# Row maxima of two query tiles by one reduction over a two-bank buffer

### Which function is being tuned?

```python
def _attn_ref(q, k, v):
    B, H, S, D = q.shape                      # 4, 8, 1152, 64
    q_pool = q.reshape(B, H, S // 2, 2, D).mean(axis=3)
    scores = 1.0 / np.sqrt(D) * np.matmul(q_pool, k.transpose(0, 1, 3, 2))
    scores = scores - np.max(scores, axis=-1, keepdims=True)
    attn = np.exp(scores)
    attn = attn / (np.sum(attn, axis=-1, keepdims=True) + 1e-09)
    return np.matmul(attn, v)

def _moe_ref(x, w_in, w_out, g_ln):           # x 2304 x 512, w_in 512 x 1024, w_out 1024 x 512
    h = x @ w_in
    e = np.exp(h - np.max(h, axis=-1, keepdims=True))
    solu = h * (e / (np.sum(e, axis=-1, keepdims=True) + 1e-09))
    mu, var = np.mean(solu, axis=-1, keepdims=True), np.var(solu, axis=-1, keepdims=True)
    return ((solu - mu) / np.sqrt(var + 1e-06) * g_ln) @ w_out
```

### What does the change do?

The two one-bank buffers `smax_ps` become one buffer of two banks. The products of two query tiles go into its two banks, and one `reduce_max` over both gives two values, 7 instructions instead of 14 a head. The semaphores count pairs. Pair o now waits until the reduction of pair o-1 is done, in the first head for that of pair o-2, since that one uses the two banks of `st_ps[1]` in turn with `smax_ps`. The lists of all four engines are put in a new order.

```diff
--- before.py
+++ after.py
@@ -52,7 +52,7 @@
     NCH = KT // CH
     CW = CH * P
     KH = KT * P // 2
-    MAXIMA = NCH * FULL + 2
+    MAXIMA = NCH * FULL // 2 + 1
     XW = D + 1
     VW = 2 * D + 1
     V_TOP = 4096.0
@@ -148,7 +148,7 @@
         denom = sb("denom", [P, FULL], fp32, attn)
         rdenom = sb("rdenom", [P, QT], fp32, attn)
         tr_ps = pb("tr_ps", [P, 512], attn)
-        smax_ps = [pb(f"smax_ps{r}", [P, 512], attn) for r in range(2)]
+        smax_ps = pb("smax_ps", [P, 2, 512], attn)
         st_ps = [pb(f"st_ps{r}", [P, 2, 512], attn) for r in range(2)]
         pv_ps = pb("pv_ps", [P, 512], attn)
         attn.close()
@@ -293,15 +293,16 @@
 
             return st_ps[0][:, c - 1, :] if first_pair(m) and c > 0 else tr_ps
 
-        def maxima_bank(m, o):
-
-            if first_pair(m):
-                return (smax_ps[0], smax_ps[1], st_ps[1][:, 0, :], st_ps[1][:, 1, :])[o % 4]
-            return smax_ps[(MAXIMA * m.j + o) % 2]
-
-        def maxima_tile(o):
-
-            return (o // FULL, o % FULL) if o < NCH * FULL else (o - NCH * FULL, FULL)
+        def maxima_banks(m, o):
+
+            return st_ps[1] if first_pair(m) and o % 2 == 1 else smax_ps
+
+        def maxima_tiles(o):
+
+            if o == MAXIMA - 1:
+                return ((0, FULL), (1, FULL))
+            c, j = o // (FULL // 2), 2 * (o % (FULL // 2))
+            return ((c, j), (c, j + 1))
 
         def scores_of(n, t):
             return st_ps[(KT * n.j + t) % 2][:, :, 0:QH]
@@ -538,16 +539,16 @@
             def step(n):
 
                 low_part(n - 1, 2)
+                begin_projections(n + 1, 0)
                 low_part(n - 1, 3)
                 split_v(n)
                 split_k(n + 3)
+                begin_projections(n + 1, 1)
                 low_part(n, 0)
+                low_part(n, 1)
+                begin_projections(n, 2)
                 if n.j % 2 == 0:
                     split_q(n + 4)
-                begin_projections(n + 1, 0)
-                low_part(n, 1)
-                begin_projections(n + 1, 1)
-                begin_projections(n, 2)
 
             attention(pool, step)
 
@@ -674,17 +675,20 @@
 
             def step(n):
 
+                if n.j % 2 == 1:
+                    place_q(n + 3, 1)
+                exp_high(n + 1, 0)
                 exp_full(n + 1, 0)
+                exp_high(n + 1, 1)
                 begin_projections(n, 0)
                 begin_projections(n, 10)
-                if n.j % 2 == 1:
-                    place_q(n + 3, 1)
-                exp_high(n + 1, 1)
+                begin_projections(n, 11)
                 exp_full(n + 1, 1)
                 if n.j % 2 == 1:
                     place_q(n + 3, 2)
                 exp_high(n + 1, 2)
                 exp_full(n + 1, 2)
+                begin_projections(n, 2)
                 exp_high(n + 1, 3)
                 exp_full(n + 1, 3)
                 exp_high(n + 1, 4)
@@ -692,22 +696,19 @@
                 place_k(n + 3, 0)
                 exp_high(n + 1, 5)
                 exp_full(n + 1, 5)
+                begin_projections(n, 1)
                 place_k(n + 3, 1)
                 exp_high(n + 1, 6)
                 exp_full(n + 1, 6)
+                exp_high(n + 1, 7)
                 move_first_maxima(n + 2)
-                exp_high(n + 1, 7)
-                begin_projections(n, 11)
-                begin_projections(n, 2)
                 exp_full(n + 1, 7)
+                begin_projections(n, 12)
                 place_k(n + 3, 2)
                 exp_high(n + 1, 8)
-                begin_projections(n, 1)
-                begin_projections(n, 12)
                 exp_full(n + 1, 8)
                 if n.j % 2 == 0:
                     place_q(n + 4, 0)
-                exp_high(n + 2, 0)
                 begin_projections(n, 13)
 
             attention(act, step)
@@ -808,11 +809,13 @@
 
                 if not m.within(0, HEADS):
                     return
-                c, j = maxima_tile(o)
-                wide = CW if j < FULL else KH // 2
+                c, j = maxima_tiles(o)[0]
                 dve.wait_ge(smax_scored, m.count(lambda h: MAXIMA * h + o + 1))
-                nc.vector.reduce_max(chunk_max[:, m.j % 2, j, c:c + 1],
-                                     maxima_bank(m, o)[:, 0:wide], AX.X).then_inc(smax_reduced, 1)
+                if j < FULL:
+                    wide, found = CW, chunk_max[:, m.j % 2, j:j + 2, c]
+                else:
+                    wide, found = KH // 2, chunk_max[:, m.j % 2, FULL, 0:2]
+                nc.vector.reduce_max(found, maxima_banks(m, o)[:, :, 0:wide], AX.X).then_inc(smax_reduced, 1)
 
             def finish_max(m):
 
@@ -955,44 +958,37 @@
             def step(n):
 
                 begin_projections(n, 6)
+                reduce_scores(n + 2, 2)
+                begin_projections(n, 2)
                 low_part(n + 1, 0)
-                reduce_scores(n + 2, 7)
-                reduce_scores(n + 2, 8)
-                begin_projections(n, 2)
+                reduce_scores(n + 2, 3)
+                reduce_scores(n + 2, 4)
                 begin_projections(n, 7)
-                row_vmax(n + 2)
                 begin_projections(n, 10)
-                reduce_scores(n + 2, 9)
-                reduce_scores(n + 2, 10)
+                begin_projections(n, 8)
                 low_part(n + 1, 2)
-                begin_projections(n, 8)
-                reduce_scores(n + 2, 11)
-                reduce_scores(n + 2, 12)
+                reduce_scores(n + 2, 5)
                 begin_projections(n, 11)
                 low_part(n + 1, 4)
+                reduce_scores(n + 2, 6)
+                finish_max(n + 2)
                 begin_projections(n, 9)
-                reduce_scores(n + 2, 13)
-                finish_max(n + 2)
+                begin_projections(n, 3)
+                row_vmax(n + 2)
                 reduce_scores(n + 3, 0)
-                begin_projections(n, 3)
                 begin_projections(n, 4)
+                low_part(n + 1, 6)
+                begin_projections(n, 12)
                 reduce_scores(n + 3, 1)
-                begin_projections(n, 12)
-                reduce_scores(n + 3, 2)
-                low_part(n + 1, 6)
-                reduce_scores(n + 3, 3)
-                reduce_scores(n + 3, 4)
                 begin_projections(n, 13)
                 scale_of_v(n + 2)
                 begin_projections(n, 14)
+                low_part(n + 1, 8)
                 begin_projections(n, 15)
-                reduce_scores(n + 3, 5)
                 begin_projections(n, 16)
-                low_part(n + 1, 8)
                 begin_projections(n, 17)
                 normalize(n)
                 begin_projections(n + 1, 5)
-                reduce_scores(n + 3, 6)
 
             attention(dve, step)
 
@@ -1092,10 +1088,9 @@
 
                 if not m.within(0, HEADS):
                     return
-                c, j = maxima_tile(o)
-                if j == 0:
-                    pe.wait_ge(k_placed, m.count(lambda h: NCH * h + c + 1))
-                if o == NCH * FULL:
+                if o < MAXIMA - 1 and maxima_tiles(o)[0][1] == 0:
+                    pe.wait_ge(k_placed, m.count(lambda h: NCH * h + maxima_tiles(o)[0][0] + 1))
+                if o == MAXIMA - 1:
                     pe.wait_ge(k_paired[m.j % 2], m.count(lambda h: 32 * (h // 2 + 1)))
                     pe.wait_ge(q_paired[m.j // 2 % 2], m.count(lambda h: 32 * (h // 4 + 1)))
                 if o == 0:
@@ -1107,17 +1102,18 @@
 
                         pe.wait_ge(q_doubled[m.j // 2 % 2], m.count(lambda h: 16 * (h // 4 + h // 2 % 2)))
                 if first_pair(m):
-                    if o >= 4:
-                        pe.wait_ge(smax_reduced, o - 3)
+                    if o >= 2:
+                        pe.wait_ge(smax_reduced, o - 1)
                 else:
-                    pe.wait_ge(smax_reduced, m.count(lambda h: MAXIMA * h + o - 1))
-                if j < FULL:
-                    keys = kT_both[m.j % 2][:, c * CW:(c + 1) * CW]
-                else:
-                    keys = k_pair[:, m.j % 2, c * KH // 2:(c + 1) * KH // 2]
-                nc.tensor.matmul(maxima_bank(m, o)[:, 0:CW if j < FULL else KH // 2],
-                                 qT_max[:, m.j % UH, j * P:(j + 1) * P], keys,
-                                 start=True, stop=True).then_inc(smax_scored, 1)
+                    pe.wait_ge(smax_reduced, m.count(lambda h: MAXIMA * h + o))
+                for b, (c, j) in enumerate(maxima_tiles(o)):
+                    if j < FULL:
+                        keys = kT_both[m.j % 2][:, c * CW:(c + 1) * CW]
+                    else:
+                        keys = k_pair[:, m.j % 2, c * KH // 2:(c + 1) * KH // 2]
+                    last = nc.tensor.matmul(maxima_banks(m, o)[:, b, 0:CW if j < FULL else KH // 2],
```

(49 more changed lines are left out.)

### What did one profiled run look like?

The page is one execution under the profiler, slowest core; times in us unless marked ns, Lnnn a source line. Parts: engine busy times, 40 slices in busy tenths (PEclk is TensorE's granted clock), DMA queues, the critical chain, the costliest instruction groups (busy, mean ns, idle before and its releaser), DMA issues.

```text
span 715.3 us, 20756 instructions
## 1 busy us (share of the span) xinstructions
PE 667.8 (93%) x7176; PEld 586.6 (82%) x7176; DVE 570.6 (80%) x1152; ACT 463.1 (65%) x842; POOL 408.4 (57%) x375
## 2 busy tenths in 40 slices
PE   4699999899999999999999999878999999999997
PEld 3588988789889889898898898767888888888876
DVE  8699988989999999999999988867656565567553
ACT  2488888789889888898898898663222222323412
POOL 5489898798898998988988975721100101010000
PEclk9799999999999999999999999999999999999999
DMA  5666665576566566656676743421010101001002
GB/s 177 158 141 134 149 134 135 122 146 156 120 142 153 139 126 152 146 119 150 166 176 164 169 94 63 124 51 31 16 31 15 29 15 29 15 18 27 15 16 44
DMA packets 92100, 71.61 MB, mean 100 GB/s; under 512 B 67872, under 2 KB 67872, under 8 KB 92064
## 3 DMA queue, kind: packets, MB, share of 16 engines
q1 hardware_dynamic: 91840, 71.12, 44.3%
q10 hardware_dynamic: 224, 0.00, 0.0%
HBM read 32.51 MB, written 4.72 MB: 52 GB/s over the span
## 4 chain that ended last, share of the span: by engine, by line
PE 68%; DVE 17%; issue 5%; ACT 3%; DMA 3%; SPq 2%; DVEq 1%; POOL 0%; ACTq 0%
PE h_ps L1201 13%; PE y_ps L1315 12%; PE st_ps L1141 9%; PE smax_ps L1118 7%; PE st_ps L1142 7%; DVE chunk_max L814 6%; PE pv_ps L1166 4%; DVE p_low L844 4%; PE pv_ps L1171 4%; PE pv_ps L1167 3%; DVE p_low L840 3%; PE zt_ps L1302 2%; SPq L345 2%; DMA qT<-neg_max 2%; PE tr_ps L1072 2%
## 5 line engine op out<-in xcount | busy, mean ns | idle before, releaser
L814 DVE TENSOR_REDUCE chunk_max<-smax_ps 128x1 f32<-128x384 f32 (+1 forms) x442 | 228.6, 536 | 24.2 <-PE smax_ps L1118 22.3
L607 ACT ACTIVATE p_high<-st_ps 128x576 f16<-128x576 f32 x288 | 188.0, 653 | 55.8 <-PE st_ps L1142 52.7
L503 POOL TENSOR_TENSOR p_low<-p_pool,p_high 128x576 f16<-128x576 f32 x128 | 177.2, 1397 | 49.2 <-ACT p_pool L627 46.3
L1166 PE MATMUL pv_ps<-v_parts,p_high 128*128 128x65 f16 x1440 | 149.2, 194 | 3.4 <-DVE x_all L880 2.3
L1167 PE MATMUL pv_ps<-v_parts,p_high 128*128 128x64 f16 x1440 | 147.3, 193 | 0.0
L1166 PEld LDWEIGHTS pv_ps<-v_parts,p_high 128*128 128x128 f16 x1440 | 123.5, 98 | 17.8 <-issue 4.0
L524 POOL TENSOR_TENSOR rstd<-spread,neg_half 128x1 f32<-128x1 f32 x18 | 9.9, 551 | 208.9 <-DVE spread L908 208.9
L1167 PEld LDWEIGHTS pv_ps<-v_parts,p_high 128*128 128x128 f16 x1440 | 126.5, 98 | 0.0
L1171 PE MATMUL pv_ps<-v_parts,p_low 128*128 128x65 f16 x1152 | 124.6, 194 | 0.0
L1171 PEld LDWEIGHTS pv_ps<-v_parts,p_low 128*128 128x128 f16 x1152 | 106.9, 97 | 0.0
L1141 PE MATMUL st_ps<-qT,odd_kT 128*128 128x288 f32 x288 | 89.3, 323 | 12.0 <-DVE p_low L844 8.2
(11 more groups left out here) (119 smaller groups left out, 1563.7 us busy)
## 6 DMA issues: line engine op xcount, KB each, us to landing
k_raw<-in_k SPq DMA_DIRECT2D x32, 288.0 KB, 3.4
q_raw<-in_q SPq DMA_DIRECT2D x16, 576.0 KB, 4.3
v_raw<-in_v SPq DMA_DIRECT2D x32, 288.0 KB, 2.9
qT<-qT SPq DMA_DIRECT2D x16, 288.0 KB, 3.7
even_kT<-even_kT SPq DMA_DIRECT2D x16, 288.0 KB, 3.3
k_pair<-even_kT SPq DMA_DIRECT2D x32, 144.0 KB, 3.7
odd_kT<-odd_kT SPq DMA_DIRECT2D x16, 288.0 KB, 3.3
k_pair<-odd_kT SPq DMA_DIRECT2D x32, 144.0 KB, 3.5
```

The lines of the kernel that those rows point to most:

```text
L503: nc.gpsimd.tensor_tensor(low_of(r, t), p_pool[:, s, :], high_of(r, t), ALU.subtract).then_inc(pool_low, 1)
L607: nc.scalar.activation(high_of(r, t).rearrange("p (g c) -> p g c", g=2), scores_of(n, t), ACT.Exp, scale=SM_SCALE)
L814: nc.vector.reduce_max(chunk_max[:, m.j % 2, j, c:c + 1], maxima_bank(m, o)[:, 0:wide], AX.X).then_inc(smax_reduced, 1)
L1166: nc.tensor.matmul(sums, high, v_parts[:, r, t, D:VW], start=(t == 0), stop=False)
```

### How fast was the old version?

| | |
|---|---|
| time, median of 2 runs | 718.31 us (716.85 to 719.76) |
| the profiled execution | 717.36 us, its span 715.3 us |
| busy, share of the span: PE | 667.8 us, 93% |
| DVE | 570.6 us, 80% |
| ACT | 463.1 us, 65% |
| POOL | 408.4 us, 57% |
| chain that ended last, by engine | PE 68%, DVE 17%, issue 5%, ACT 3%, DMA 3% |
| mean granted clock of TensorE | 0.988 |

### Did it help?

The edit cost 1.5% of the run time.

The changed kernel takes 729.87 us (median of 2 runs, 727.29 to 732.45), against 718.31 us before: a ratio of 1.0148, 95% interval 1.0101 to 1.0196. It is slower by 1.5%; the medians are 11.6 us apart. The profiled execution has a span of 730.3 us, before 715.3 us.

What follows compares the result with a forecast made beforehand. TensorE was taken to bound the heads, VectorE close behind. Old stalls of 0.75 less a new 0.65 us a head gave 3 us, plus 1 us at the start: 718 - 4 = 714 us, range 698 to 733.

Steps and rivals of the forecast that it cites:

- VectorE has less to do: In the heads, seven fixed costs a head fall away on VectorE: 0.3 to 0.8 us a head less.
- The projections are unchanged: The projections, 255 us with no maxima in them, were taken as unchanged.
- The stall for the remainder goes: In the heads, TensorE's weight loads no longer wait for a remainder, 0.51 us in the one head read.
- A stall for the reduction takes its place: In each head, pair 3 waits 0.5 to 1 us for pair 2's reduction; 0.65 us was charged.
- TensorE's stalls of before become gain: In the heads, at most TensorE's stalls, 0.75 us a head, can go: 32 x 0.75 = 24 us.

### Why was the prediction wrong?

The prediction was 714 us, slightly faster, and the measured time is 729.87 us, slower by 1.5%. It lies in the range that was given, 698 to 733 us, but on the other side of no change.

- **VectorE has less to do (held).** The prediction had 0.3 to 0.8 us a head less (with its own 1.01 us for two reductions and 0.98 us for a wide one the low end is 0.2). With the order and all else kept, fourteen narrow reductions kept VectorE busy on the maxima for 52.87 us of 100, and seven wide ones for 49.13 us (both in the new order, the wide ones with each pair in a bank of its own and two banks in turn), 3.7 us in 7.2 heads, 0.5 us a head.
- **The projections are unchanged (held).** From the last head's maxima to the end it is 260.0 us before and 260.1 us after.
- **The stall for the remainder goes (right for the changed kernel, but only moved).** TensorE's weight loads waited for it 10.7 us in 340 us of heads before, and 0.8 us in the changed kernel. With the pairs in two buffers it is back at 7.4 us, and at 7.8 us with the copy done by a reduction as well. So the wait for the reduction had stood in front of it; VectorE's saving had not removed it.
- **A stall for the reduction takes its place (right in kind and place, too dear).** The prediction saw it come at pair 3, behind the remainder and the normalization, and charged 0.5 to 1 us a head for the single buffer. The trace of the changed kernel shows it there, 0.56 us in one head, but not in every head. With each pair in one bank and the two banks used in turn, and all else the same (the copy done by a reduction in both), the time fell from 722.4 to 716.6 us: the single buffer costs 5.8 us, 0.18 us a head, not 0.65. (That kernel leaves out the maximum of the first query tile of each pair, which its partner's product overwrites; number, size and duration of the instructions stay.)
- **TensorE's stalls of before become gain (failed).** This is the step that gave the wrong sign. The prediction set 0.75 us a head, 24 us in all, read from the stalls of one head (over 340 us the same two waits of the weight loads come to 14.4 us, 0.59 us a head), against 0.65 us for the new stall, and kept 3 us. But with the new stall taken away and the copy done by a reduction, the wide reduction still took 0.9979 (0.9957 to 1.0000) of the time before: of the 24 us about 3 at most arrived (0.0043 x 718), though VectorE was busy for 4.7 us in a hundred less. In the place of the old stalls TensorE waited at the scores, for ScalarE (weight loads: 9.7 us in 340 us, before 4.4), for the DMA of the maxima (9.8, before 4.1), and still for the remainders (7.8, before 10.7). The removal of the waits that show was taken for the removal of their time.
- **A held-up copy (not foreseen).** The sum had no term for VectorE being held by GpSimd. In the changed kernel's timing the copy of two values on 64 partitions that joins the two halves of a head's last query tile meets a GpSimd instruction in five heads and takes over 1 us instead of 0.17. Doing it by a reduction, which took 0.15 us in all 32 heads, brought the changed kernel from 729.9 to 722.4 us, 7.5 us. The same edit in the kernel before changed nothing (ratio 1.0004).

The slowdown of the changed kernel has two causes, then. The wide reduction holds both banks of the only buffer, so that products and reductions no longer overlap (5.8 us). And in the timing of the wide reduction in the new order the copy behind the last reduction is caught by GpSimd, with one buffer or two (7.5 us). Together that is 13.3 us, from 729.9 to 716.6 us when both are undone. Taken in the other order the two come out alike: 5.2 us for the two buffers (729.9 to 724.7) and then 8.1 us for the copy (724.7 to 716.6), the latter between two kernels with the same granted clock in every stretch looked at. The figures that start from the changed kernel are the weaker ones: it has two runs, 5 us apart, and in its trace the clock was 0.98 between 30 and 200 us, against 1.00 with the copy done by a reduction. In the last twenty heads, where the clock was 1.00 in all the kernels (180 to 455 us), the traces say the same with smaller sizes: 285.3 us in the changed kernel, 280.3 with the copy done by a reduction, 282.3 with two buffers, 276.9 with both, and 276.3 before. That is 5.0 to 5.4 us for the copy and 3.1 to 3.4 us for the buffer, of the 9.1 us that those heads lost. The new order by itself is no cause. With narrow reductions it took 716.7 us, and the wide reduction in the old order took 754.5 us, 25 us more than in the new.

Still open: why the copy is caught in one head of four and not in two (GpSimd's extra work for the queries comes every second head). The traces show what comes before it: in all seven heads behind 190 us in which the copy took over 1 us, four of the changed kernel and three of the one with two buffers, the remainder that VectorE takes from exponentials in SBUF shortly before took 1.68 to 1.88 us, and 0.75 to 1.47 us in the other heads; GpSimd was taking remainders at that time. Such a long remainder also stays in one head of four when the copy is done by a reduction, and that head takes 14.5 us instead of 13.8. No run removed it. Open too is what sets the pace of 13.8 us a head once both causes are gone.

### What carries over to other kernels?

Before merging two instructions over two buffers into one, write down for each buffer when it is given back, not only what the merged instruction saves: half a microsecond a head saved on VectorE bought almost nothing here, and the lost second buffer cost 6 us. A stall that disappears from the list of waits may only stand behind another one; look whether it is back when that one is taken away. A tiny VectorE copy between SBUF places can take as long as the GpSimd instruction it meets; where it stands at the end of a chain that others wait for, do it in a form that GpSimd doesn't hold up (here a reduction over one element), and look at its longest duration, not at its mean. When a reordering comes with a change of instruction, run the order alone and the instruction alone: here the order alone cost nothing, and the instruction alone 5%, part of which may be held copies and a lower clock.

### What did the runs show of the hardware?

- A copy of two values on 64 partitions took 1.04 to 1.27 us instead of 0.17 us when a GpSimd `tensor_tensor` had started before it, and ended within 0.03 us of that instruction's end (ten copies, in three kernels). The same values moved by a reduction over one element took 0.15 us, also where they lay wholly under such an instruction (four times in the changed kernel with this edit).
- The cost of such a hold-up is larger than the hold-up: about 0.9 us held made 1.8 us more in four heads of the kernel with two buffers (57.05 against 55.24 us). In the next head a VectorE `tensor_tensor` of 128x576 with both inputs in SBUF then overlapped GpSimd's next one and took 1.61 to 1.62 us; where no copy had been held it took 0.75 us in that place.
- A reduction over two banks takes 954 ns for 2 x 384 columns, against 552 ns for 384 in one bank.
